# Block-diagonal q and v stored with their zeros, weights stored by chunk, other dummy matmuls, experts in alternating order

### What is the reference?

```python
# q, k, v: (4, 8, 576, 64) f32; attention inside chunks of 64 rows
scores = matmul(q_c, k_c.T) / sqrt(64); attn = softmax(scores)
x = matmul(attn, v_c)                   # as (2304, 512)
# first MoE, dense: 4 experts, w1 (4, 512, 1024), w2 (4, 1024, 512)
p = domain_probs / (domain_probs.sum(-1) + 1e-9)
x = sum_e p[:, e] * (relu(x @ w1[e]) @ w2[e])
# second MoE, top 1 of 8 experts
idx = argmax(x @ w_gate); gate = softmax(x @ w_gate)[idx]
out[idx == e] = gate * (relu(x[idx == e] @ v1[e]) @ v2[e])
```

### What does the change do?

q and v come from DRAM with the zero blocks in them, so that each tile is one transfer of 4 KB a partition in place of two transfers of 256 B pieces, of twice the bytes; the memsets and the waits on them are gone. The weights lie in DRAM by chunk, 4 KB contiguous a partition (before 1 KB pieces for w1 and 2 KB for w2). In the first three tiles the dummies are 10 ahead, none inside a tile's scores (before one after h = 2 and h = 5), 4 after each tile, then 3 (before 9, and 6 after the third tile). The fourth weight chunk is issued ahead of `domain_probs`, `w_gate` is loaded after attention, and the normalising of `dp` comes after the three `xlo`. The places by rank of size become 0, 2, 4, 6, 7, 5, 3, 1: large and small by turns.

```diff
     def source(m1, m2, e, c):
-        if c < NW // 2:
-            a = m1.rearrange("e (k p) f -> e p k f", p=P)[ds(e, 1)]
-            return a[:, :, :, c * FC:(c + 1) * FC].rearrange("o p k f -> (o p) k f")
-        r = (c - NW // 2) * RC
-        a = m2.rearrange("e (r p) d -> e p r d", p=P)[ds(e, 1)]
-        return a[:, :, r:r + RC, :].rearrange("o p r d -> (o p) r d")
+        a = (m1 if c < NW // 2 else m2)[ds(e, 1), c % (NW // 2)]
+        return a.rearrange("o p a b -> (o p) a b")
...
             for j in range(TG):
-                for c in range(2):
-                    sp.dma_start(qT[c * DH:(c + 1) * DH, j, :, c * C:(c + 1) * C],
-                                 q_rows[j * P + c * DH:j * P + (c + 1) * DH]).then_inc(qk_in[j], 16)
-            for c in range(TG):
+                sp.dma_start(qT[:, j, :, :], q_rows[j * P:(j + 1) * P]).then_inc(qk_in[j], 16)
+            for c in range(NW // 2):
                 load_w(0, w1, w2, 0, c)
             sp.dma_start(dp[:, :, :], domain_probs.rearrange("(t p) e -> p t e", p=P)).then_inc(sem("dp_in"), 16)
-            sp.dma_start(wg[:, :, :], w_gate.rearrange("(t p) e -> p t e", p=P)).then_inc(sem("wg_in"), 16)
-            for c in range(TG, NW // 2 + 1):
-                load_w(0, w1, w2, 0, c)
+            load_w(0, w1, w2, 0, NW // 2)
...
-            gp.memset(qT[0:DH, :, :, C:2 * C], 0.0).then_inc(sem("q_zeroed"), 1)
-            gp.memset(vbd0[0:C, :, :, DH:2 * DH], 0.0).then_inc(sem("v0_zeroed"), 1)
-            gp.memset(vbd[0:C, :, :, DH:2 * DH], 0.0).then_inc(sem("v_zeroed"), 1)
...
             for j in range(TG):
-                for odd in range(2):
-                    act.dma_start(vbd0[odd * C:(odd + 1) * C, 2 * j:2 * j + 2, :, odd * DH:(odd + 1) * DH], v[j, odd])\
-                        .then_inc(v_first[j], 16)
+                act.dma_start(vbd0[:, 2 * j:2 * j + 2, :, :], v_rows[j * P:(j + 1) * P]).then_inc(v_first[j], 16)
...
-                vec.tensor_scalar(swap[:, :], rank_, -2.0, 16.0, ALU.mult, ALU.add)
-                then(vec.tensor_scalar(place_, rank_, 2.0, -1.0, ALU.mult, ALU.add), "order_step", 4)
+                vec.tensor_scalar(swap[:, :], rank_, -2.0, float(2 * E2 - 1), ALU.mult, ALU.add)
+                then(vec.tensor_scalar(place_, rank_, 2.0, None, ALU.mult), "order_step", 4)
+                vec.tensor_tensor(place_of[:, :], place_, swap[:, :], ALU.min)
                 then(vec.tensor_tensor(place_, place_, swap[:, :], ALU.min), "order_step", 5)
-                then(vec.tensor_scalar(place_of[:, :], place_, 0.0, None, ALU.max), "order_step", 6)
-                vec.tensor_scalar(place_, place_, 0.0, None, ALU.max)
...
-                    if between is not None and h in (2, 5):
-                        between(1)
...
-            warm(9)
-            pe.wait_ge(sem("q_zeroed"), 2)
+            warm(10)
             for j in range(TG):
-                pe.wait_ge(qk_in[j], 48)
-                score(j, j, Q0_B[j], warm)
+                pe.wait_ge(qk_in[j], 32)
+                score(j, j, Q0_B[j])
+                warm(4)
             pe.wait_ge(sem("ident_ready"), 1)
-            pe.wait_ge(sem("v0_zeroed"), 2)
-            warm(6)
+            warm(3)
...
```

More of the change, by code:

```diff
@@ L19, in chunked_attention_then_two_moes @@
     P = 128
-    B, NCH, DH, H, C = q.shape
+    NT, P2, H, _ = q.shape
+    B, NCH, DH, _, C = k.shape
     S = NCH * C
@@ L23, in chunked_attention_then_two_moes @@
     N = B * S
-    E1, _, F = w1.shape
+    E1, _, _, _, FC = w1.shape
     E2 = v1.shape[0]
-    NT = N // P
+    assert NT == N // P and P2 == P
     KT = D // P
+    NW = 8
+    F = FC * (NW // 2)
     FT = F // P
@@ L31, in chunked_attention_then_two_moes @@
     NG = NT // TG
-    NW = 8
-    FC = F // (NW // 2)
     RC = FT // (NW // 2)
@@ L233, in source @@
     def source(m1, m2, e, c):
-        if c < NW // 2:
-            a = m1.rearrange("e (k p) f -> e p k f", p=P)[ds(e, 1)]
-            return a[:, :, :, c * FC:(c + 1) * FC].rearrange("o p k f -> (o p) k f")
-        r = (c - NW // 2) * RC
-        a = m2.rearrange("e (r p) d -> e p r d", p=P)[ds(e, 1)]
-        return a[:, :, r:r + RC, :].rearrange("o p r d -> (o p) r d")
-    q_rows = q.rearrange("b n d h s -> (b n d) h s")
+        a = (m1 if c < NW // 2 else m2)[ds(e, 1), c % (NW // 2)]
+        return a.rearrange("o p a b -> (o p) a b")
+    q_rows = q.rearrange("t p h s -> (t p) h s")
+    v_rows = v.rearrange("t p c r d -> (t p) c r d")
     k_rows = k.rearrange("b n d h s -> (b n d) h s")
@@ L254, in load_qk @@
             def load_qk(t, j):
-                for c in range(2):
-                    sp.dma_start(qT[c * DH:(c + 1) * DH, j, :, c * C:(c + 1) * C],
-                                 q_rows[ds(t * P + c * DH, DH)]).then_inc(qk_in[j], 16)
+                sp.dma_start(qT[:, j, :, :], q_rows[ds(t * P, P)]).then_inc(qk_in[j], 16)
                 sp.dma_start(kT[:, j, :, :], k_rows[ds(t * P, P)]).then_inc(qk_in[j], 16)
             def load_v(t):
-                for odd in range(2):
-                    sp.dma_start(vbd[odd * C:(odd + 1) * C, :, :, odd * DH:(odd + 1) * DH],
-                                 v[ds(t, 1), odd].rearrange("t s c r d -> (t s) c r d")).then_inc(v_in, 16)
+                sp.dma_start(vbd[:, :, :, :], v_rows[ds(t * P, P)]).then_inc(v_in, 16)
             def load_w(set_, m1, m2, e, c):
@@ L308, in _ @@
             sp.wait_ge(sem("o_psum"), NT)
+            sp.dma_start(wg[:, :, :], w_gate.rearrange("(t p) e -> p t e", p=P)).then_inc(sem("wg_in"), 16)
             def reload(e, c, w1_, w2_, src_e):
@@ L659, in spread @@
                 return a.unsqueeze(2).to_broadcast([a.shape[0], rows_, n])
-            vec.memset(qT[DH:2 * DH, :, :, 0:C], 0.0).then_inc(sem("q_zeroed"), 1)
-            vec.memset(vbd0[C:2 * C, :, :, 0:DH], 0.0).then_inc(sem("v0_zeroed"), 1)
-            vec.memset(vbd[C:2 * C, :, :, 0:DH], 0.0).then_inc(sem("v_zeroed"), 1)
             def shift(t, bank=Q_B, p=probs[:, :, :]):
@@ L713, in first_xlo @@
                                   xhi[:, :, j * P:(j + 1) * P], ALU.subtract).then_inc(sem("xlo_first"), 1)
-            first_xlo(0)
+            for j in range(TG):
+                first_xlo(j)
+            dve.wait_ge(sem("xlo_first"), TG)
+            dve.sem_inc(sem("xg_ready"), 1)
             dve.wait_ge(sem("dp_in"), 16)
@@ L719, in _ @@
             then(vec.reciprocal(dsum[:, :], dsum[:, :]), "dp_step", 3)
-            first_xlo(1)
             vec.tensor_tensor(dp[:, :, :], dp[:, :, :], spread(dsum[:, :], NT, E1), ALU.mult)
-            first_xlo(2)
-            dve.wait_ge(sem("xlo_first"), TG)
-            dve.sem_inc(sem("xg_ready"), 1)
             def take_hlo(n, f):
@@ L839, in order_experts @@
                 then(vec.reduce_sum(rank_, cells, axis=X), "order_step", 3)
-                vec.tensor_scalar(swap[:, :], rank_, -2.0, 16.0, ALU.mult, ALU.add)
-                then(vec.tensor_scalar(place_, rank_, 2.0, -1.0, ALU.mult, ALU.add), "order_step", 4)
+                vec.tensor_scalar(swap[:, :], rank_, -2.0, float(2 * E2 - 1), ALU.mult, ALU.add)
+                then(vec.tensor_scalar(place_, rank_, 2.0, None, ALU.mult), "order_step", 4)
+                vec.tensor_tensor(place_of[:, :], place_, swap[:, :], ALU.min)
                 then(vec.tensor_tensor(place_, place_, swap[:, :], ALU.min), "order_step", 5)
-                then(vec.tensor_scalar(place_of[:, :], place_, 0.0, None, ALU.max), "order_step", 6)
-                vec.tensor_scalar(place_, place_, 0.0, None, ALU.max)
[L847 to L850, removed]
+                then(vec.tensor_scalar(swap[:, :], place_of[:, :], 2.0, float(8 * E2), ALU.is_ge, ALU.mult), "order_step", 6)
+                then(vec.tensor_tensor(cells, col(ids), row(place_), ALU.is_equal), "order_step", 7)
+                then(vec.tensor_tensor(cells, cells, row(ids), ALU.mult), "order_step", 8)
+                then(vec.reduce_sum(at_, cells, axis=X), "order_step", 9)
                 vec.tensor_copy(expert_at[:, :], at_).then_inc(sem("order_ready"), 1)
@@ L1057, in _, with score @@
             mm, tr = nc.tensor.matmul, nc.tensor.transpose
-            def score(t, j, bank=Q_B, between=None):
+            def score(t, j, bank=Q_B):
                 for h in range(H):
                     last = mm(psum[:, bank, h * C:(h + 1) * C], qT[:, j, h, :], kT[:, j, h, :], start=True, stop=True)
-                    if between is not None and h in (2, 5):
-                        between(1)
                 last.then_inc(sem("s_psum"), 1)
@@ L1090, in attention @@
                     if stage == "score":
-                        pe.wait_ge(qk_in[j], (g + 1) * 48)
+                        pe.wait_ge(qk_in[j], (g + 1) * 32)
                         pe.wait_ge(sem("shifted"), t)
@@ L1097, in attention @@
                     else:
-                        pe.wait_ge(v_in, (t + 1 - TG) * 32)
+                        pe.wait_ge(v_in, (t + 1 - TG) * 16)
```

(19 more changed lines are left out.)

### What did one profiled run look like?

The page is one execution under the profiler, slowest core; times in us unless marked ns, Lnnn a source line. Parts: engine busy times, 40 slices in busy tenths (PEclk is TensorE's granted clock), DMA queues, the critical chain, the costliest instruction groups (busy, mean ns, idle before and its releaser), DMA issues.

```text
span 1232.6 us, 18555 instructions
## 1 busy us (share of the span) xinstructions
PE 1207.6 (98%) x6388; PEld 1070.5 (87%) x6389; DVE 462.6 (38%) x939; ACT 267.2 (22%) x416; POOL 315.5 (26%) x192
## 2 busy tenths in 40 slices
PE   8999999999999999999999999999998999999986
PEld 6999999999999999999999998899985888888875
DVE  4432442432222222222222223334356555555543
ACT  1222222223111113211112311122133011131420
POOL 7300000006000005100001500101047853185892
PEclk9999999999999999999999999999998999999998
DMA  9322112013000003000001200000273441272730
GB/s 245 78 52 55 47 51 60 9 49 97 1 0 0 0 0 119 17 0 0 0 0 59 77 26 27 1 25 26 79 181 118 123 149 72 68 249 73 252 129 21
DMA packets 92639, 81.11 MB, mean 66 GB/s; under 512 B 48255, under 2 KB 72959, under 8 KB 92610
## 3 DMA queue, kind: packets, MB, share of 16 engines
q1 hardware_dynamic: 84594, 67.88, 18.5%
q0 software_dynamic: 4416, 11.30, 3.0%
q10 hardware_dynamic: 3600, 1.57, 0.6%
HBM read 71.12 MB, written 10.92 MB: 67 GB/s over the span
## 4 chain that ended last, share of the span: by engine, by line
PE 91%; issue 2%; POOL 2%; DMA 2%; DVE 1%; ACT 1%; POOLq 0%; SPq 0%; DVEq 0%; ACTq 0%
PE psum L1135 14%; PE psum L1137 14%; PE psum L1136 14%; PE psum L1166 10%; PE psum L1168 10%; PE psum L1167 10%; PE psum L1338 3%; PE psum L1063 3%; PE psum L1340 3%; PE psum L1339 3%; PE psum L1080 3%; POOL weights_r L417 2%; PE psum L1325 1%; PE psum L1185 1%; DMA weights<-in_moe_w 1%
## 5 line engine op out<-in xcount | busy, mean ns | idle before, releaser
L417 POOL TENSOR_TENSOR weights_r<-weights,weights_r 128x1024 fp32r<-128x1024 f32 x96 | 232.1, 2443 | 678.6 <-ACT weights_r L570 677.8
L1135 PE MATMUL psum<-xhi,weights_r 128*128 128x384 f32 x768 | 261.0, 340 | 1.1 <-DVEq L724 0.4
L1137 PE MATMUL psum<-xhi,weights_r 128*128 128x384 f32 x768 | 257.0, 335 | 0.0
L1136 PE MATMUL psum<-xlo,weights_r 128*128 128x384 f32 x768 | 256.8, 334 | 0.0
L1166 PE MATMUL psum<-weights_r,hhi 128*128 128x512 f32 x576 | 228.7, 397 | 0.0
L1168 PE MATMUL psum<-weights_r,hlo 128*128 128x512 f32 x576 | 225.1, 391 | 0.0
L1167 PE MATMUL psum<-weights_r,hhi 128*128 128x512 f32 x576 | 224.5, 390 | 0.0
L730 DVE SCALAR_TENSOR_TENSOR hlo<-psum,hhi 128x384 fp32r<-128x384 f32 x192 | 106.9, 557 | 262.8 <-ACT hhi L565 262.8
L565 ACT ACTIVATE hhi<-psum 128x384 fp32r<-128x384 f32 x192 | 94.5, 492 | 510.8 <-PE psum L1137 510.3
L1135 PEld LDWEIGHTS psum<-xhi,weights_r 128*128 128x128 f32 x768 | 144.3, 188 | 4.3 <-DVE xlo L691 2.2
L1136 PEld LDWEIGHTS psum<-xlo,weights_r 128*128 128x128 f32 x768 | 144.3, 188 | 0.7
(11 more groups left out here) (172 smaller groups left out, 1147.8 us busy)
## 6 DMA issues: line engine op xcount, KB each, us to landing
weights<-in_moe_w SPq DMA_DIRECT2D x96, 512.0 KB, 5.4
qT<-in_q SPq DMA_DIRECT2D x36, 128.0 KB, 3.1
x_rows<-xfin SPq DMA_DIRECT2D x18, 256.0 KB, 2.3
kT<-in_k SPq DMA_DIRECT2D x15, 256.0 KB, 3.4
vbd<-in_v SPq DMA_DIRECT2D x30, 128.0 KB, 2.8
kT<-in_k ACTq DMA_DIRECT2D x3, 256.0 KB, 4.3
vbd<-in_v ACTq DMA_DIRECT2D x6, 128.0 KB, 7.3
meta<-slot_table SPq DMA_DIRECT2D x25, 1.0 KB, 2.5
```

The costliest lines, as they stand in the source:

```text
L417: gp.tensor_tensor(rounded(set_, 1, c), raw(set_, c), rounded(set_, 0, c).bitcast(F32), ALU.subtract).then_inc(sem("w_lo"), 1)
L1135: mm(out_, ahi, bhi, start=(i == 0), stop=False)
L1136: mm(out_, ahi, blo, start=False, stop=False)
L1137: last = mm(out_, alo, bhi, start=False, stop=(i == n - 1))
```

### What were the times without the change?

| | us |
|---|---|
| median of 3 runs (lowest to highest) | 1233.73 (1231.23 to 1233.78) |
| the profiled execution, its own time | 1234.42 |
| its span in the profile | 1232.6 |
| PE busy | 1207.6 (98%) |
| DVE busy | 462.6 (38%) |
| POOL busy | 315.5 (26%) |
| ACT busy | 267.2 (22%) |
| chain that ended last: PE | 91% |

### Did it help?

The kernel now needs 0.63% less time.

| | median, us | lowest to highest | runs |
|---|---|---|---|
| before | 1233.73 | 1228.93 to 1235.65 | 7 |
| changed | 1225.41 | 1224.27 to 1225.87 | 7 |

The ratio of changed to before is 0.9937 (95% interval 0.9922 to 0.9953), 8.3 us less by the medians; the times of before also scatter four times as widely. The profiled execution of the changed kernel took 1224.27 us, its span is 1222.6 us. Two profiles differ by 10.0 us where the medians differ by 8.3, since the profiled execution of before (1234.42 us) was one of its longer ones and that of the changed kernel its shortest.

What follows compares the result with a forecast made beforehand. PE was taken to bound the kernel, with gains only where it idles or runs dummies. 1233.7 - 3.5 (order) - 0.4 x 6 (start) = about 1228, likeliest 1229.0 us, range 1223.0 to 1233.5.

Steps and rivals of the forecast that it cites:

- two branches for the clock: Head, during the scores: TensorE stays at 1.2 GHz, or its clock rises before them, given 40%; entered the sum as 0.4 x 6.
- q lands sooner although it has twice the bytes: Head: one large transfer should bring q near 6 us; scores had started at 7.35 us after 2.08 us of waiting.
- The clock stays low during the scores: Head: at 1.2 GHz, 1.35 us earlier and 1.3 us more dummies cancel; first hidden product stays near 34.24 us.
- The other branch: Head: the longer dense start lets the clock rise before the scores; they and their dummies halve, worth 5 to 7 us; 40%.
- The size of the start: Head: 5 to 7 us if the clock rises before the scores, until softmax on DVE limits; 40%.
- The order is worth 3.5 us: Last experts: PE's waits of 1.95 and 1.57 us for POOL's low parts of the last expert should go.
- Each large expert behind a small one does not make PE wait: Experts by turns: the four-block expert already followed a small one without a wait; the opposing case had 2 us at places 2 and 4.
- Memsets, packets and issue time in the main part are worth nothing: Main part: memsets, packet sizes and issue time are off PE's path, worth 0.

### Why was the prediction right, and where it was off?

The prediction said 1229.0 us with a range of 1223.0 to 1233.5 and 0.68 for faster; measured were 1225.41 us, ratio 0.9937. The main cause of the outcome is in two parts. First, TensorE goes to 2.4 GHz at about 6.9 us instead of about 23, because q is there when the first dummies end and PE has no gap: the first product of the first MoE starts at 26.29 us instead of 34.24 in the profiles. Second, large and small experts by turns take away two waits of PE for the low parts of the last expert's weights (1.95 and 1.57 us), which POOL makes. Undone one at a time: with the old order and all the rest new the kernel took 1228.37 us (ratio 0.9976), with the new order alone 1228.12 (0.9972), both against 1231.65. Their product is 0.9948, within the interval of the whole, 0.9922 to 0.9953.

The forecast of 1229.0 us was set just above a sum of about 1228: 1233.7 us less 3.5 us for the order less 0.4 x 6 us for the start, a mean over two branches for the clock. By the branch taken as likelier it would have been 1230.2 us, by the other 1223.2 to 1225.2, and the measured time lies beside the second. That the forecast came within 3.6 us owes something to this mixing; the direction and the order's part came by their mechanism.

- **q lands sooner although it has twice the bytes.** Predicted near 6 us; with 9 dummies ahead the scores started at 5.08 us, before at 7.35. Right, and q was there by 5.1 us, sooner than predicted. The first 16 us moved 333 GB/s in place of 216.
- **The clock stays low during the scores, so that more dummies and earlier q cancel and the first product stays near 34.24 us.** This was taken as the likelier case (0.6) and is the step that failed. The other branch, a rise before the scores worth 5 to 7 us, came: 7.95 us between the two profiles. The prediction laid that rise to the longer dense start and named 10 dummies and hardly a gap.
- **What the early rise hung on.** The gap ahead of the scores was what mattered, not the pattern of the dummies: the old dummies with the new data took 1222.64 us with the first product at 24.88; the new dummies with the old data took 1231.29 against 1231.65 (ratio 1.0001). Shortening the gap on the old data, with 14 dummies in place of 9, brought the first product to 27.83 us and the time to 1228.4 against 1232.18. A gap of 1.6 us made in the changed kernel by halving the first dummies put its first tile back at 1.2 GHz and cost 1.8 us of median, 1225.55 against 1223.78. By the distances of equal matmuls, as an estimate, the rise came between 4.2 and 6.9 us in all eight profiles without a gap ahead of the scores and in the two with 14 or 15 dummies on the old data. In three of the four others, with gaps of 1.6 to 2.1 us behind 5 to 10 dummies, it came at 11.4, 13.7 and 23 us; in the fourth, after a gap of 2.66 us, the clock was up at 7.94 us, down at 9.51 us and up again by 20.5 us. The Trainium skill says in "TensorE: Matmul & The Clock Gate", section "Part 1: The HAM clock gate", that the default state is throttled, activity releases it, and the point of the rise varies by run. The runs agree, with 5.2 to 6.9 us in the eight profiles without a gap. The times scatter over 3.7 to 9.6 us in kernels with a gap ahead of the scores, but over 1.6 us in five executions with 14 dummies; without a gap over 1.3 to 3.3 us.
- **The size of the start.** The branch that came was priced at 5 to 7 us. The profiles have 7.95 us, but not all of that is the change's. The start of before varies by itself; with the same code another profile had its first product at 32.22 us. By the times, all but the order is worth 0.24% (0.15 to 0.33), some 3 us, and by the whole less the order alone some 4 to 5 us, so rather less than the 5 to 7. More runs would be needed to say which.
- **The order is worth 3.5 us.** Right: 3.5 us by the medians (1231.65 less 1228.12; the interval of the ratio, 0.9958 to 0.9987, allows 1.6 to 5.2), and 4.0 us in the profiles, where the stretch from the first gathered rows to the end is on average 291.2 us in four kernels with the old order and 287.2 in six with the new.
- **Each large expert behind a small one does not make PE wait.** Right: the changed kernel has no wait for low parts from 860 us on, although POOL stores six blocks between the two halves of two experts.
- **Memsets, packets and issue time in the main part are worth nothing.** For the weights right: in their old layout the kernel took 1224.74 us against 1223.78, ratios 0.9929 and 0.9926. The memsets, the doubled v, the later load of `w_gate` and the moved `dp` were not tried by themselves.
- **What the sum left out.** In the profiles 2.6 us were lost again between the first product and the first transposes of gathered rows, 1.4 of them in the stretch from the first transposes of hidden rows to those of gathered rows (10.2 us against 8.8), which ends with a wait for these rows. I laid the 1.4 to larger weight pieces, and that fell: with the old pieces the stretch was 11.5 us, longer than ever. Issuing 2 MB of weights one batch later shortened it from 9.5 to 7.4 us and removed the wait, and it was 7.4 us again in a second kernel with that edit, so their being in flight with the gathers has a part in it. Why it varies from 8.3 to 11.5 us without that edit stays open. The other 1.2 us, between the first product and the hidden rows, are within what varies: this stretch was 899.3 us in the profile of the changed kernel, 897.7 in a second profile of it, and 898.1 before.

The path through the start was not at its end either. With the old dummies' pattern, fewer dummies behind it and another order of the three tiles the first product moved to 23.84 us and the time did not (1223.12), for PE then waited 1.50 us for k of the next group, queued behind 1.5 MB of weights. With that load ahead of the weights, and the 2 MB later, the kernel took 1217.54 us against 1232.46 of before, ratio 0.9875.

### What carries over to other kernels?

Read TensorE's clock at the start of a kernel from the distance between equal dummies, and have dummies run until the first data are there. Here gaps of 1.6 to 2.7 us behind 2.3 to 4.5 us of dummies put off a lasting rise from at most 6.9 us to 11.4 us or later, and when it came then differed from profile to profile. When a stretch is shortened, look which load was hidden behind it and sits in a queue behind bulk weights, since that is the next wait. Where loading a stage's weights takes longer than the shortest stage, keep short stages apart.

### What did the runs show of the hardware?

- A raised clock falls again with PE at work: 0.38 us a dummy at 8.63 us, 0.63 us at 9.51 us, in a kernel whose PE had been idle for 2.66 us ahead of 7.94 us. Over a gap of 1.20 us, behind 14 dummies, it stayed up.
- It is down at the start of the second MoE as well, before and after the change. In the changed kernel PE waited 3.33 us for the hidden rows, and its matmuls from 928.79 us come 0.43 us apart, those from 932.08 us 0.23 us. Before, behind a wait of 2.63 us, it was the same; the granted clock of 930 to 942 us was 0.83 before and 0.78 after.
- The granted-clock column reads 1.00 over the first 15 us while 16 score records take 3.65 us in one kernel and 1.89 us in another; a lower clock from the very start does not show in it.
- q as one transfer of 4 KB a partition took 1.35 us to issue for three tiles, in pieces of 256 B 4.83 us for the six transfers.
